# Pooled attention with a mixing MLP: the next tile's exponential ahead of the copy of this tile's transposes

## The edit

In ScalarE's step t the exponential is now that of tile t + 1 (of the next pair's tile 0 in step 8). It stands behind the copy of the values (`copy_out`, steps 3 and 7), and ahead of the scaling of the halves (step 0) and of the copy of tile t's transposes. The exponential of the very first tile stands ahead of the loop. In TensorE's step 0 the turn of the mid tile's halves stands behind the values instead of ahead of them. The waits inside the functions are unchanged.

```diff
 (TensorE, step t)
                         if not (last and t == MID):
                             scores(*ahead, begin=first and t < MID)
-                        if t == 0 and not first and not (isinstance(i, int) and i == 1):
-                            turn_halves(i - 2)
                         if t in VALUES_AT and not first:
                             values(m - 1 + p, 1 - p, *VALUES_AT[t])
                         if t == TURN_AT and not first:
                             turn_out(i - 1)
+                        if t == 0 and not first and not (isinstance(i, int) and i == 1):
+                            turn_halves(i - 2)
                         turn_probs(i, p, t, first)
 (ScalarE, step t)
-                        softmax(i, p, t, first)
+                        ahead = (i, p, t + 1) if t < MID else (i + 1, 1 - p, 0)
                         if t in COPY_AT and not first:
                             copy_out(i - 1, COPY_AT[t])
+                        if not (last and t == MID):
+                            softmax(*ahead, first and t < MID)
                         if t == 0 and not first and not (isinstance(i, int) and i == 1):
                             normalise_halves(i - 2)
                         copy_probs(i, t, first)
...
+                softmax(0, 0, 0, True)
                 each_pair(act, pair)
```

## The computation

```python
# q, k, v: (4, 8, 1152, 64); pairs of neighbouring queries are averaged
q_pool = q.reshape(B, H, S // 2, 2, D).mean(axis=3)
scores = scale * np.matmul(q_pool, k.transpose(0, 1, 3, 2))
scores = scores - np.max(scores, axis=-1, keepdims=True)
attn = np.exp(scores)
attn = attn / (np.sum(attn, axis=-1, keepdims=True) + 1e-09)
attn_out = np.matmul(attn, v)
x = attn_out.transpose(0, 2, 1, 3).reshape(B, S, H * D)      # (4, 576, 512)
h = x.transpose(0, 2, 1) @ U @ V                             # rank 32
u = x + h.transpose(0, 2, 1)
ch = np.maximum(u @ w_ch1, 0.0) @ w_ch2                      # 512 -> 2048 -> 512
out = u + ch
```

## Where the time went without the edit

| | |
|---|---|
| time, median of 3 runs | 897.56 us (897.01 to 900.3) |
| the profiled execution: its own time | 893.62 us |
| the profiled execution: its span | 891.8 us |
| granted TensorE clock, mean | 0.998 of full speed |
| TensorE matmuls busy | 861.2 us (97%) |
| VectorE busy | 436.8 us (49%) |
| ScalarE busy | 360.1 us (40%) |
| GpSimd busy | 297.0 us (33%) |

### Its profile

How to read it: one execution, slowest core, us unless ns; L and a number is a source line. 1 busy time by engine, 2 the same in 40 slices (tenths; PEclk the granted TensorE clock), 3 DMA queues, 4 the chain that set the end, 5 groups by cost and what they waited for, 6 DMA issues and landing times. The chain is left out here.

```text
span 891.8 us, 15630 instructions
## 1 busy us (share of the span) xinstructions
PE 861.2 (97%) x5888; PEld 678.8 (76%) x5888; DVE 436.8 (49%) x496; ACT 360.1 (40%) x671; POOL 297.0 (33%) x208
## 2 busy tenths in 40 slices
PE   4789999999999999999999999999999999999998
PEld 3566666766666766666657999999999999899997
DVE  5867877777877777878516213212212212212111
ACT  4656666666666666666414421111111111111110
POOL 3675775555775555770037520000000000000000
PEclk9999999999999999999999999999999999999999
DMA  5898888898888898985658000000000000001001
GB/s 203 221 240 223 221 221 210 239 257 219 230 210 223 233 252 226 228 218 136 154 169 285 1 1 36 1 1 36 1 1 35 0 0 35 0 0 35 1 0 36
DMA packets 47746, 112.31 MB, mean 126 GB/s; under 512 B 10336, under 2 KB 14432, under 8 KB 47712
## 3 DMA queue, kind: packets, MB, share of 16 engines
q1 hardware_dynamic: 34464, 73.30, 30.9%
q10 hardware_dynamic: 13248, 38.54, 15.8%
HBM read 50.46 MB, written 4.72 MB: 62 GB/s over the span
## 5 line engine op out<-in xcount | busy, mean ns | idle before, releaser
L540 DVE TENSOR_REDUCE neg_max<-trio 128x1 f32<-128x1152 f32 x144 | 194.3, 1349 | 70.5 <-PE trio L310 70.2
L854 DVE SCALAR_TENSOR_TENSOR hT<-trio,hT 128x384 fp32r<-128x384 f32 x96 | 53.6, 558 | 274.4 <-ACT hT L798 274.4
L431 ACT ACTIVATE probs<-trio,neg_max 128x1152 f32<-128x1152 f32 x144 | 175.4, 1218 | 20.3 <-DVE stage L550 12.4
L711 PE MATMUL trio<-w_hi,hT 128*128 128x512 f32 x576 | 179.1, 392 | 0.0
L798 ACT ACTIVATE hT<-trio 128x384 fp32r<-128x384 f32 x96 | 47.2, 491 | 306.3 <-PE trio L700 306.3
L349 PE MATMUL solo<-pT,v_keysA 128*64 128x256 f32 x576 | 160.9, 391 | 2.7 <-DMA pT<-stage 2.7
L349 PE MATMUL solo<-pT,v_keysB 128*64 128x256 f32 x576 | 160.9, 391 | 0.0
L550 DVE STREAM_TRANSPOSE stage<-probs 128x768 f32<-128x768 f32 x144 | 139.3, 968 | 25.1 <-DMA pT<-stage 24.9
L700 PE MATMUL trio<-uT_hi,w_hi 128*128 128x384 f32 x384 | 131.0, 341 | 0.0
L700 PE MATMUL trio<-uT_lo,w_hi 128*128 128x384 f32 x384 | 129.4, 337 | 0.0
L700 PE MATMUL trio<-uT_hi,w_lo 128*128 128x384 f32 x384 | 128.8, 335 | 0.0
(11 more groups left out here) (84 smaller groups left out, 1301.9 us busy)
## 6 DMA issues: line engine op xcount, KB each, us to landing
pT<-stage SPq DMA_DIRECT2D x256, 120.0 KB, 3.3
pT<-stage SPq DMA_DIRECT2D x256, 96.0 KB, 5.1
w_raw<-in_moe_w_ch_dram SPq DMA_DIRECT2D x16, 512.0 KB, 9.7
q_rawA<-in_q_dram ACTq DMA_DIRECT2D x14, 576.0 KB, 6.3
q_rawB<-in_q_dram ACTq DMA_DIRECT2D x14, 576.0 KB, 7.2
k_rawA<-in_k_dram ACTq DMA_DIRECT2D x16, 384.0 KB, 7.3
k_rawB<-in_k_dram ACTq DMA_DIRECT2D x16, 384.0 KB, 7.2
v_keysA<-in_v_dram ACTq DMA_DIRECT2D x16, 288.0 KB, 3.8
```

The costliest lines, as they stand in the source:

```text
L431: nc.scalar.activation(probs[(p + t) % 2][:, :].rearrange("p (c n) -> p c n", c=3), score_banks(p, t), ACT.Exp, bias=neg_max[:, t:t + 1], ...
L540: nc.vector.tensor_reduce(neg_max[:, t:t + 1], score_banks(p, t), XY, ALU.max, negate=True).then_inc(max_ready, 1)
L711: mm = pe.matmul(ps_acc[:, n, :], hT[:, a, f % 2, n * P:(n + 1) * P], w2[b][:, f, :], start=(f == 0 and e == 0), stop=(f == NF - 1 and e = ...
L854: nc.vector.scalar_tensor_tensor(out=hT[:, 1, f % 2, :], in0=ps_h[:, f % 2, 0:C3], scalar=0.0, in1=hT[:, 0, f % 2, :].bitcast(F32), op0=AL ...
```

## Forecast, written ahead of the run

TensorE was taken as nearly full in the attention (128.17 of 130 us busy). From 897.6 us, plus 26 for the new step 0 waits, minus 5 for the gaps, came 919 us, range 905 to 932.

## Timing with the edit

The kernel now needs 2.5% more time.

The kernel with the change took 921.81 us (median of 4 runs, 918.36 to 923.42), the kernel before 898.8 us beside it: a ratio of 1.0252, with a 95% interval of 1.0213 to 1.029. It is slower by some 23 us.

A forecast was written before the change was run, and what follows sets the result against it.

The forecast's parts named there:

- The wait in step 0: Step 0 of 14 pairs: transposes wait for scaling behind tile 1's exponential, starting near 205.3, not 203.50; 1.85 us each, 26 us.
- The gain in the other steps: Attention: with the exponential a tile ahead, transposes wait for values and copy only; returns at most some 5 us.
- TensorE's gaps: TensorE's idle time from 70 to 200 us, busy 128.17 of 130: some 0.37 us per pair, about 15 pairs.
- moving the halves' turn wouldn't shorten the wait: Step 0: putting the halves' turn behind the values leaves the new wait of some 1.85 us as it is.
- The way to the other side: Step 0: early exponentials finish tile 1's before the values end, hiding the wait; 892 us, unlikely (faster by over 0.5%: 0.07).
- the ring's end: Removing the attention's cycle: exponential releases transposes, copy follows, ScalarE's next exponential comes only behind it; some 5 us at most.

## Looking back

### Why the prediction was right, and where its sum was off

The kernel came out slower, at 921.8 us, where 919 us had been forecast. The main cause is the one that was given: in step 0 of 14 head pairs TensorE's transposes of tile 0 (`turn_probs`) wait for the scaling of the mid tile's halves (`normalise_halves`), and ScalarE now does that scaling only behind tile 1's exponential (`softmax`). The interval from tile 8's transposes to tile 0's grew from 3.66 to 5.37 us in the mean, 23.9 us in 14 pairs, and 23.0 us of idle time of TensorE end with that scaling. With the scaling alone put back ahead of that exponential the interval fell to 4.59 us, and the kernel took 905.6 us. With the exponential ahead in steps 1 to 7 only, and the orders of before in steps 0 and 8, it was 3.66 us again, and the kernel took 893.2 us, a little under the 898.2 us of the kernel before.

Point by point:

- The wait in step 0 was put at 1.85 us in 14 pairs, 26 us, from the end of tile 1's maximum, an exponential and the scaling. Its own terms add to 1.82 us (203.33 + 1.36 + 0.63 - 203.50). It measured 1.71 us, 23.9 us. The forecast was a little too large for two reasons: the exponential lets ScalarE's own scaling begin after 1.21 us (187.26 to 188.47), not after the 1.36 us that it takes to release TensorE; and in 5 of the 14 pairs of before this interval had taken 3.8 us, not the 3.58 of the one that was read.
- The gain in the other steps was bounded by TensorE's gaps at 5 us. At full clock, tile 0 to tile 3 takes 7.68 us where it took 8.0; with the halves' turn put back, where these intervals ran at full clock in all 14 pairs, this was 3.8 us. Tile 3 to tile 8 gained 0.2 to 0.4 us in all; why so much less wasn't tested. So the sum kept within the bound, but the gaps didn't show where it would come from: of the 8.0 us of one pair before (176.99 to 184.99) TensorE, whose ends are modelled, counts as idle for 0.12 us only, and 0.3 us came back there.
- That moving the halves' turn wouldn't shorten the wait held: with the turn put back ahead of the values, the interval took the same 5.37 us.
- The term that was missing is the clock. The sum priced an idle wait by its length alone. In 6 of the 14 pairs of the profiled execution the granted clock fell behind the wait, and tile 0 to tile 3 took 9.17 to 9.25 us in place of 7.68: 1.5 us each, 9 us. Eight useless transposes in the wait brought the clock from 70 to 200 us from 0.96 to 1.00 and the kernel to 914.8 us.
- That the forecast came within 3 us of the time is in part luck. Between the two traces the kernel lost 30 us, not the 21 that were forecast; between the medians it lost 23, because the profiled execution of before, which gave the rows, was 5 us quicker than the median of its kernel. Where a median execution of before spends those 5 us wasn't traced. The granted clocks of its 18 later runs go with their times, from 1.000 at 891.38 us to 0.992 at 902.28 us; by an estimate from these, 0.008 of some 900 us is 7 of the 11 us between the two, so the clock may have a part in the time of before as well.
- The way to the other side, that tile 1's exponential would be done before the values end, didn't come about: in the trace after it began at 187.26, when TensorE had already done the values and begun the halves' turn (187.09).

### What to carry to other kernels

When an engine's order is changed so that one long operation goes ahead, look at each short operation that it overtakes, and at who waits for that: here 0.6 us of scaling, needed once in nine steps, cost six times what the ring's end returned in the other steps. A reordering in a loop may have to leave out the one step that has extra work; in this kernel that made a loss of 2.5% a gain of half a per cent. An idle wait on TensorE should be priced with what the clock does behind it, and where one can't be removed, splitting it in two or filling it with unused work may pay: it was worth 6 to 7 us here.

### What the runs showed of the hardware

With the change, TensorE had one idle wait of 1.35 to 1.78 us per pair of 28 us and was busy for 93% of a long stretch (120.97 of 130 us). The granted clock fell behind that wait in 6 of 14 pairs: behind 5 of the 9 waits of 1.69 to 1.78 us, and behind 1 of the 5 shorter ones. So waits of the same length had both outcomes. With the halves' turn put back ahead of the values, nearly the same idle time came in two pieces, of 0.75 to 1.01 and 0.60 to 0.85 us, and the clock fell behind none of them in 14 pairs; nor did it with the scaling put back, which left waits of 0.81 to 0.98 us. This is one traced execution of each kernel. The kernel before shows the fall too, once, in an early pair: TensorE waited 2.07 us for transfers up to 54.87, and the granted clock is 0.50 from 57 to 59 us.

In the pair that was read after the change, the wait ended at 159.65 and the matmuls of the values became longer from 161.43 on (0.59 and then 0.63 us, where the same shape takes 0.38 us at 191.39); from 166.3 on, the granted clock was back at 1.00. The levels are the chip's 2.4 and 1.2 GHz; the 0.79 and 0.70 are means over windows that hold both.

The Trainium skill, in the page "TensorE: Matmul & The Clock Gate", Part 1, says that the clock is gated by how busy TensorE has been recently, with a full and a half rate. The traces agree: with useless work in the wait the granted clock from 70 to 200 us was 1.00, without it 0.96.
